# Relu's rows stored by ScalarE in quadrants and fetched in one transfer, second weight matrix loaded whole

### What is the reference?

```python
# attention gives x [4, 576, 512]; then, for every token, one of E = 8 experts
e = int(np.argmax(logits[b, s]))          # or the expert of the token before, by a local gate
p = softmax(logits[b, s])
h = np.maximum(x[b, s] @ w1[e], 0.0)      # w1 [8, 512, 1024]
out[b, s] = p[e] * (h @ w2[e])            # w2 [8, 1024, 512]
```

### What was edited?

ScalarE, not SyncE, issues the stores of relu's rows, right behind relu: four transfers, one for each quarter of the columns, with 1 KB runs, laid out in DRAM in the order in which the rows are wanted. SyncE fetches them with one transfer of 4 KB rows, where it had four with 1 KB runs. SyncE asks for both pieces of the next expert's second matrix in one place of its order, where the first piece stood. ScalarE rounds the second piece ahead of `h_hi`, VectorE forms its remainder ahead of `h_tr`; before, both came after these. A new semaphore tells SyncE that ScalarE has passed that piece.

```diff
+        HW = F // QUADS
...
-            def load_half_w2(piece, par, e, at):
+            def load_next_w2(par, e, at):
 
                 for place in (0, PLACE):
                     with sp.If(at == place):
-                        load_w2(e, place, piece, par)
-                if piece == 0:
-                    with sp.If(e == 0):
                         for i in range(PIECES):
-                            sp.sem_inc(s_w2_in[i][par], 16)
+                            load_w2(e, place, i, par)
+                with sp.If(e == 0):
+                    for i in range(PIECES):
+                        sp.sem_inc(s_w2_in[i][par], 16)
...
-            def h_store(t, par):
-                for n in range(2):
-                    wait(sp, s_relu, 2 * t + n + 1)
-                    sp.dma_start(h_rows[par, :, n * 512:(n + 1) * 512],
-                                 h_act[:, n * 512:(n + 1) * 512]).then_inc(s_hw[n], 16)
-
             def h_back(t, par):
                 wait(sp, s_ht, 2 * t)
-                for a in range(QUADS):
-                    wait(sp, s_hw[a // 2], 16 * (t + 1))
-                    sp.dma_start(h_part[32 * a:32 * a + 32, :].rearrange("p (s n) -> p s n", s=QUADS),
-                                 h_rows[par].rearrange("(s i) (a n) -> a i s n", s=QUADS, a=QUADS)[a]).then_inc(s_hp, 16)
+                for n in range(2):
+                    wait(sp, s_hw[n], 32 * (t + 1))
+                sp.dma_start(h_part[:, :], h_rows[par]).then_inc(s_hp, 16)
...
-            def tile(t, par, w1=True, w2=True, rest=None):
+            def tile(t, par, w1=True, w2=True):
...
-                h_store(t, par)
...
+                wait(sp, s_relu, 2 * t + 2)
                 if w1:
                     load_next(load_w1, s_w1_in, 1 - par, *next_w1, 0, 1)
                 h_back(t, par)
-                if rest:
-                    load_half_w2(1, par, *rest)
                 if w1:
                     load_next(load_w1, s_w1_in, 1 - par, *next_w1, 1, PIECES)
                 if w2:
 
                     wait(sp, s_y, t - 1)
-                    load_half_w2(0, 1 - par, *next_w2)
-                    return next_w2
+                    wait(sp, s_w2_seen, t - 1)
+                    load_next_w2(1 - par, *next_w2)
...
                 for n in range(2):
                     cols = slice(n * 512, (n + 1) * 512)
 
-                    wait(act, s_hw[n], 16 * t)
+                    wait(act, s_hw[n], 32 * t)
                     nc.scalar.activation(h_act[:, cols].rearrange("p (a c j) -> p a c j", a=2, j=32),
                                          hidden[:, 2 * n:2 * n + 2], ACT.Relu).then_inc(s_relu, 1)
+
+            def h_store(t, par):
+                for n in range(2):
+                    wait(act, s_relu, 2 * t + n + 1)
+                    for a in (2 * n, 2 * n + 1):
+                        act.dma_start(h_rows[par].rearrange("(a i) (s n) -> a s i n", a=QUADS, s=QUADS)[a],
+                                     h_act[:, a * HW:(a + 1) * HW]).then_inc(s_hw[n], 16)
...
                 relu(t, par)
+                h_store(t, par)
+                if late:
+                    half_next_w2(t - 3, 1, 1 - par, half - 1 + par)
+                act.sem_inc(s_w2_seen, 1)
                 h_hi(t - 1, 1 - par)
                 if x:
                     x_hi(t + 2, par)
 
-                if late:
-                    half_next_w2(t - 3, 1, 1 - par, half - 1 + par)
                 if w:
                     split_next_hi(t, half + 1, s_w1_in[par], s_w1_hi, 0, W1C)
                 half_next_w2(t - 2, 0, par, half)
...
             def h_tr(t):
-                wait(dve, s_hp, 16 * QUADS * (t + 1))
+                wait(dve, s_hp, 16 * (t + 1))
...
+                if late:
+                    split_next_lo(t - 3, s_w2_hi, s_w2, W1C, W2C, 1, PIECES)
                 h_tr(t - 1)
                 if x:
                     x_tr(t + 2, par, half + 2 + par)
                 h_lo(t - 1, 1 - par)
                 if x:
                     x_lo(t + 2, par)
-                if late:
-                    split_next_lo(t - 3, s_w2_hi, s_w2, W1C, W2C, 1, PIECES)
                 y_scale(t - 2, par, half)
```

More of the change, by code:

```diff
@@ L314, in build @@
         s_w2_in = [[sem("s_w2_in00"), sem("s_w2_in01")], [sem("s_w2_in10"), sem("s_w2_in11")]]
-        s_w2_hi, s_w2 = sem("s_w2_hi"), sem("s_w2")
+        s_w2_hi, s_w2, s_w2_seen = sem("s_w2_hi"), sem("s_w2"), sem("s_w2_seen")
         s_first2_in = sem("s_first2_in")
@@ L550, in tile @@
                     wait(sp, s_y, t - 1)
-                    load_half_w2(0, 1 - par, *next_w2)
-                    return next_w2
-            h_store(0, 0)
+                    wait(sp, s_w2_seen, t - 1)
+                    load_next_w2(1 - par, *next_w2)
             h_back(0, 0)
@@ L559, in _ @@
             tile(1, 1, w2=False)
-            rest = None
             for t in range(2, SURE):
-                rest = tile(t, t % 2, rest=rest)
+                tile(t, t % 2)
             used = sp.value_load(tab_end[0:1, E - 1:E], min_val=1, max_val=MT)
@@ L565, in _ @@
                 with sp.If(used > t):
[L566 to L569, removed]
+                    tile(t, t % 2, w1=(t < MT - 1))
         @block.gpsimd
@@ L982, in _ @@
             relu(0, 0)
+            h_store(0, 0)
             x_hi(2, 0)
@@ L986, in _ @@
             relu(1, 1)
+            h_store(1, 1)
             h_hi(0, 0)
```

### What did one profiled run look like?

How to read it: one execution, slowest core, us unless ns; L and a number is a source line. 1 busy time by engine, 2 the same in 40 slices (tenths; PEclk the granted TensorE clock), 3 DMA queues, 4 the chain that set the end, 5 groups by cost and what they waited for, 6 DMA issues and landing times.

```text
span 468.2 us, 13652 instructions
## 1 busy us (share of the span) xinstructions
PE 432.3 (92%) x3910; PEld 340.1 (73%) x3911; DVE 305.0 (65%) x510; ACT 228.1 (49%) x399; POOL 304.1 (65%) x321
## 2 busy tenths in 40 slices
PE   7999999998989898999889999999899989699993
PEld 3878888887867455788658877887688868488872
DVE  5677887785867786884825935583484847846450
ACT  3777777775776232364234525252363537434210
POOL 6868777785889116887856775487385864877211
PEclk9999999998999989999997999999799999999997
DMA  8989999999496592678569568956969897875330
GB/s 166 188 159 183 178 190 176 178 200 189 102 274 140 122 354 63 189 222 261 172 221 320 152 198 277 240 166 189 291 222 280 283 277 235 262 246 166 129 116 33
DMA packets 105740, 93.78 MB, mean 200 GB/s; under 512 B 49430, under 2 KB 84246, under 8 KB 105688
## 3 DMA queue, kind: packets, MB, share of 16 engines
q1 hardware_dynamic: 99960, 81.91, 66.7%
q0 software_dynamic: 5728, 11.30, 8.2%
HBM read 71.66 MB, written 22.82 MB: 202 GB/s over the span
## 4 chain that ended last, share of the span: by engine, by line
PE 73%; DVE 7%; issue 7%; DMA 6%; SPq 2%; ACT 2%; ACTq 1%; DVEq 0%; POOL 0%; another core or an unknown queue 0%; POOLq 0%
PE psum L1703 46%; PE psum L1423 5%; PE psum L1496 3%; PE psum L1405 3%; DMA early<-k 3%; PE psum L1511 2%; PE psum L1459 2%; PE psum L1433 2%; PE psum L1525 2%; DMA h_part<-h_rows 2%; PE psum L1589 2%; PE psum L1600 2%; PE psum L1482 1%; PE psum L1472 1%; DMA early<-q 1%
## 5 line engine op out<-in xcount | busy, mean ns | idle before, releaser
L749 POOL DMA_INDIRECT tile_bufs<-x_rows,from_part x96 | 119.8, 1248 | 58.0 <-DVE x_raw L1296 28.8
L1703 PE MATMUL psum<-w_ring,xg_t 128*128 x552 | 138.5, 404 | 8.2 <-issue 7.3
L1703 PE MATMUL psum<-w_ring,h_t 128*128 x552 | 133.0, 397 | 8.3 <-DVE w_ring L1282 6.1
L1703 PEld LDWEIGHTS psum<-w_ring,xg_t 128*128 128x128 f32 x552 | 105.8, 194 | 37.0 <-issue 14.8
L1703 PEld LDWEIGHTS psum<-w_ring,h_t 128*128 128x128 f32 x552 | 105.3, 191 | 33.3 <-issue 10.2
L1282 DVE TENSOR_TENSOR w_ring<-w_ring (+1 forms) x28 | 63.4, 2290 | 28.2 <-issue 13.2
L962 ACT ACTIVATE tile_bufs<-psum 128x512 f32<-128x512 f32 x46 | 24.9, 595 | 81.1 <-PE psum L1703 37.7
L1308 DVE STREAM_TRANSPOSE h_raw<-h_part 128x512 f32<-128x512 f32 x46 | 29.9, 688 | 40.2 <-DMA h_part<-h_rows 40.2
L755 POOL DMA_INDIRECT out<-tile_bufs,to_row x23 | 29.9, 1300 | 39.1 <-DVE tile_bufs L1323 31.9
L970 ACT CAST h_t<-h_raw 128x512 fp32r<-128x512 f32 x46 | 27.2, 622 | 43.7 <-DVE h_raw L1308 41.7
L1315 DVE TENSOR_TENSOR h_t<-h_raw,h_t 128x512 fp32r<-128x512 f32 x46 | 29.0, 671 | 15.9 <-ACT h_t L970 9.6
(11 more groups left out here) (185 smaller groups left out, 617.5 us busy)
## 6 DMA issues: line engine op xcount, KB each, us to landing
w_ring<-moe_w SPq DMA_DIRECT2D x28, 1024.0 KB
h_rows<-tile_bufs SPq DMA_DIRECT2D x46, 256.0 KB
h_part<-h_rows SPq DMA_DIRECT2D x92, 128.0 KB
early<-q SPq DMA_DIRECT2D x32, 144.0 KB, 4.1
early<-k SPq DMA_DIRECT2D x32, 144.0 KB, 4.1
early<-v SPq DMA_DIRECT2D x16, 288.0 KB
x_rows<-early SPq DMA_DIRECT2D x48, 96.0 KB, 2.5
early<-v SPq DMA_DIRECT2D x32, 120.0 KB
```

The costliest lines, as they stand in the source:

```text
L749: pool.indirect_dma_start(xg[:, t % 2, s * 128:(s + 1) * 128], None, x_parts[:, :], bass.IndirectOffsetOnAxis(from_part[:, t, s:s + 1], 0) ...
L1703: ins = mm(bank[b][:, :], rows, w_ring[:, bass.ds(at + (off + c * width + n * 512), 512)], start=(c == 0 and k == 0), stop=(c == chunks - ...
```

### What were the times without the change?

| what | value |
|---|---|
| time, median of 3 runs (range) | 466.25 us (461.19 to 468.42) |
| profiled execution: its time, its span | 469.95 us, 468.2 us |
| busy, of the span: TensorE, VectorE, ScalarE | 92%, 65%, 49% |
| expert stage, first to last product | 178.8 to about 460 us |
| start to start of two successive products that wait for nothing | 5.5 us (387.48 to 392.97) |
| DMA share of 350 to 380 us, of 380 to 410 us | 0.96, 0.86 |

### Did it help?

The edit cost 16.1% of the run time.

The changed kernel takes 540.3 us (median of 10 runs, 537.6 to 550.8) where the kernel before took 466.4 us (median of 10): 1.161 times, 95% interval 1.155 to 1.167, so slower by 74 us. The profiled executions spanned 537.7 us and 468.2 us.

What follows compares the result with a forecast made beforehand. The prediction took the expert stage to be bound by TensorE: 466.25 us less 6.1 us of waits for split weights is 460.2 us, and a little off for a shorter chain at the end gives 460 us, range 453 to 468 us.

Steps and rivals of the forecast that it cites:

- the 6.1 us of waiting for split weights: TensorE's products waited twice for VectorE's split weights; asking for the second piece a tile earlier should remove both waits, 6.1 us.
- TensorE's waits for nothing named: Product waits that the profile ties to no cause, 9.4 us in the whole span; forecast to stay and scatter the runs.
- this chain: Relu's rows from relu through store and fetch to transposes, 20 us; shortening it was to give at most a few tenths.
- 1.75 us a tile for four issues in idle time: ScalarE's price for issuing the four stores of relu's rows, about 1.75 us a tile at the fetch's price, in idle time.
- The strongest way to the other side: Late-piece tiles: transposes behind relu, stores, cast and split, 8.3 of 11 us; if stretched, about 475 us; slower by over 2%: 0.07.
- its 3 us: Assumed stretch of the work up to the transposes by DMA contention, 3 us at each of seven switches of expert.
- The chances: For the changed kernel's time: faster by over 2% 0.27, within 2% 0.66, slower by over 2% 0.07.

### Why was the prediction wrong?

The forecast was 460 us, and the kernel took 540.3 us, 74 us more than the kernel before. The main cause is the shape of the new store. Cut by column quarters, with an outer dimension of 4 on the DRAM side, each of the four transfers ran on 4 of the 16 DMA engines, and all the rows of a tile went through that quarter. The trace shows it twice: the store alone kept 24.7% of the 16 engines busy, and each transfer had 132 packets, 128 of data and 4 more, where a store cut by 32-row blocks had 144, 128 and 16 more. With that shape changed, and only relu's wait for the store with it, 540.3 us became 484.5 us (typical; 489.4 us over all its runs). The Trainium skill has the rule: by its page "DMA: Bandwidth & Descriptors", section "Why a DMA increments its semaphore by 16 and not by 1", a transfer is spread over the largest number of engines up to 16 that divides the slowest dimension of both sides, and each engine that takes part posts one completion. Here the sides have 4 and 128, which gives 4, and the trace agrees with its 4 added packets; the row blocks have 32 on both sides, which gives 16, and 16 packets were added.

Point by point:

- **That the kernel is bound by TensorE, and that the 6.1 us of waiting for split weights are all there is to win: right about the wait, wrong about the gain.** With the whole load and the early rounding put into the kernel before, alone, that wait fell to 1.3 us, and the kernel took 468.8 us against 463.9 us (typical). TensorE's waits for nothing named, which the prediction left as they were, grew there from 9.4 to 14.1 us, as much as was won; why they grew is not shown. In the changed kernel they are 18.9 us.
- **"With the store on ScalarE's own queue and one fetch this chain should shorten": this step failed.** It counted who issues and how many transfers, and left the shape of the transfers out. Alone in flight the 512 KB took 6.1 us from the start of the last issue (about 80 GB/s). Beside weight loads, which moved 3.07 MB in the same stretch, they took 17.1 us; that the loads also use those few engines is the likely reason, which no run tried apart. From relu to the transposes one tile took 30 us instead of 20, of which the early cast and split, ahead of the transposes, are a part. The buffer that relu writes is single, so the next relu had to wait as well, and so did SyncE's fetch. TensorE waited 49.2 us for relu's rows, in waits of up to 10.8 us. With the rows' part of the change alone, the second matrix loaded as before, the kernel still took 521.6 us.
- **That ScalarE's queue itself helps, at 1.75 us a tile for four issues in idle time: the queue neither helped nor harmed, and the issues were put too low.** With the same quarter stores issued by SyncE the kernel took 535.7 us, in one run. The Trainium skill has this on the same page, section "Issuing engines are not separate DMA queues": transfers run on the same 16 engines whoever starts them. This pair agrees. Four issues took 2.4 us at their median of 598 ns, and 6.86 us in the tile whose rows took 30 us; there ScalarE rounded the rows of the tile before, transposed by 351.6 us, only from 355.87 us on, after these issues.
- **The strongest way to the other side, transposes behind stores, cast and split, was real but second in size.** It was given about 15 us of waits and 475 us in all; seven times its 3 us are 21, and how 15 came of them it did not say. Putting rounding and split back behind the rows, with nothing else changed, gave 20 us (540.3 to 520.2 us, a single run) with the quarter stores, and 24 us (484.5 to 460.5 us) with the stores cut by row blocks.

| typical time; rounding of the second piece | store by column quarters | store by 32-row blocks |
|---|---|---|
| ahead of the rows (as changed) | 540.3 us | 484.5 us |
| behind the rows (as before) | 520.2 us (one run) | 460.5 us |

The four times fit together: the store's shape is worth 56 and 60 us, the order 20 and 24 us. With both mended the kernel is where it was, 0.993 times the kernel before (0.988 to 0.997). The loss is settled by these two. Open is why the whole part on the second matrix, early rounding included, cost only about 5 us with the rows stored by SyncE as before, while the early rounding cost 20 to 24 us with the rows stored by ScalarE: ScalarE's issue time and the fetch were not tried apart.

The chances followed the wrong step: the rows' chain was priced by counting issues, and a range of 453 to 468 us had no room for a store that uses a quarter of the engines.

### What carries over to other kernels?

Before a DMA's layout is changed, look at the outermost dimension of both its sides: reorder the dimensions, or cut the transfer another way, so that it is a multiple of 16, as the rule cited above has it; the runs here tried 4, which used 4 engines, and 32, which used 16. The packet count of a queue, divided by its transfers and less the data runs, told here on how many engines a transfer ran. In this kernel work for the next weights belongs behind the rows that the very next product needs, even if it can be done early: ahead of them it cost 20 and 24 us with the rows stored by ScalarE.

### What did the runs show of the hardware?

A long wait of TensorE cost more here than its own length. In the changed kernel it sat idle for 10.7 us from 368.7 us; in the windows after it (length; busy time of TensorE, its weight loads, VectorE, ScalarE and GpSimd; then the granted clock, DMA share and GB/s) the clock stands at half.
```profile
368.70:379.40 10.70, 0.00 (x0) 0.00 (x0) 4.85 (x6) 3.70 (x4) 0.00 (x0) 0.60 0.51 182
379.50:382.00 2.50, 2.50 (x6) 2.02 (x7) 1.59 (x3) 1.83 (x2) 2.19 (x2) 0.50 0.54 179
382.00:384.50 2.50, 2.50 (x7) 1.92 (x7) 2.25 (x2) 2.50 (x4) 2.20 (x1) 0.52 0.25 87
384.50:387.30 2.80, 2.80 (x14) 2.30 (x13) 2.80 (x4) 0.34 (x1) 2.49 (x2) 1.00 0.38 84
```
For about 5 us it was granted 0.50 to 0.52 of full speed, the lower of its two levels (1.2 GHz), and then 1.00 (2.4 GHz). The product in it took 8.04 us, where one at full clock took 5.66 us: 2.4 us on top of the 10.8 us wait. Over the whole span the same 3,910 matmuls kept TensorE busy 11.9 us longer than in the kernel before, at a mean granted clock of 0.927 against 0.969.

Issuing the store that used few engines also took longer: 598 ns (median of 92) for a 128 KB store by column quarters and 461 ns for one by 32-row blocks, both on ScalarE.
